# Bucketed attention and two expert stages in one kernel: another order of work for each query tile, and for the passage into the experts

**Profile.** One profiled execution on the slowest core, in us unless ns is written; L12 is line 12 of the kernel. 1 busy time (PEld: TensorE's weight loads), 2 busy tenths in 40 slices (PEclk: granted clock), 3 DMA queues, 4 the chain that ended last, 5 costly groups with the idle time before them and its releaser, 6 DMA issues.

```text
span 789.6 us, 13321 instructions
## 1 busy us (share of the span) xinstructions
PE 747.3 (95%) x4286; PEld 660.5 (84%) x4286; DVE 534.1 (68%) x1092; ACT 437.7 (55%) x784; POOL 167.8 (21%) x223
## 2 busy tenths in 40 slices
PE   6999999999999894999999998999999999999995
PEld 5888889888988783989999997888888888888884
DVE  5998888888888986888888886443354434543312
ACT  4777777777777672677777775332343323433210
POOL 8374443344434524200000000000001000010001
PEclk9999999999999996999999999999999999999999
DMA  4252322223222312856667764423234322442001
GB/s 123 73 170 73 85 68 75 69 71 80 67 68 65 113 45 78 280 187 211 200 207 211 213 208 142 135 85 103 80 117 150 97 91 81 125 142 81 1 0 54
DMA packets 66198, 89.27 MB, mean 113 GB/s; under 512 B 6816, under 2 KB 48736, under 8 KB 66144
## 3 DMA queue, kind: packets, MB, share of 16 engines
q1 hardware_dynamic: 62688, 79.15, 33.5%
q0 software_dynamic: 3456, 9.44, 3.7%
HBM read 74.52 MB, written 6.29 MB: 102 GB/s over the span
## 4 chain that ended last, share of the span: by engine, by line
PE 79%; DVE 11%; issue 4%; ACT 3%; DMA 1%; POOL 0%; DVEq 0%; POOLq 0%; ACTq 0%
PE PTP L1422 25%; PE SP L1422 12%; PE SP L1441 6%; PE PTP L1434 6%; PE OT L1314 6%; PE PTP L1328 6%; PE SP L1286 5%; DVE FR L946 3%; PE SP L1442 3%; PE PTP L1435 3%; DVE AR L967 2%; PE PRB L1222 2%; ACT FR L676 2%; PE PRB L1247 2%; PE OT L1299 2%
## 5 line engine op out<-in xcount | busy, mean ns | idle before, releaser
L890 DVE TENSOR_TENSOR FR<-AR,FR 128x1024 fp32r<-128x1024 f32 (+3 forms) x191 | 181.0, 961 | 152.5 <-ACT FR L718 122.5
L1422 PE MATMUL PTP<-FR 128*128 128x512 f32 x864 | 201.6, 389 | 2.8 <-DVE FR L890 2.8
L1422 PEld LDWEIGHTS PTP<-FR 128*128 128x128 f32 x864 | 162.1, 188 | 36.7 <-issue 3.1
L718 ACT ACTIVATE FR<-AR 128x1024 fp32r<-128x1024 f32 x114 | 118.2, 1052 | 3.2 <-DMA AR<-in_moe_w_dram 3.2
L676 ACT ACTIVATE FR<-PTP 128x768 fp32r<-128x768 f32 x94 | 76.4, 813 | 59.3 <-PE PTP L1328 59.3
L647 POOL DMA_INDIRECT out_dram<-AR x12 | 11.7, 975 | 450.2 <-DVE AR L1194 448.4
L946 DVE TENSOR_TENSOR FR<-PTP,FR 128x384 fp32r<-128x384 f32 x186 | 94.9, 552 | 16.4 <-ACT FR L676 13.7
L1422 PE MATMUL SP<-FR 128*128 128x512 f32 x432 | 103.6, 389 | 0.0
L667 ACT ACTIVATE AR<-SP,AR 128x768 f32<-128x768 f32 x95 | 94.7, 997 | 10.9 <-DVE AR L940 10.8
L1422 PEld LDWEIGHTS SP<-FR 128*128 128x128 f32 x432 | 81.1, 188 | 16.8
L967 DVE TENSOR_REDUCE AR<-SP 128x1 f32<-128x768 f32 x96 | 91.0, 948 | 2.0 <-PE SP L1286 2.0
(11 more groups left out here) (145 smaller groups left out, 926.3 us busy)
## 6 DMA issues: line engine op xcount, KB each, us to landing
AR<-in_moe_w_dram SPq DMA_DIRECT2D x64, 512.0 KB, 4.2
AR<-in_moe_w_a_dram SPq DMA_DIRECT2D x18, 512.0 KB, 3.5
AR<-in_moe_w_b_dram SPq DMA_DIRECT2D x18, 512.0 KB, 3.5
AR<-in_moe_w_out_dram SPq DMA_DIRECT2D x18, 512.0 KB, 4.4
FR<-FR SPq DMA_DIRECT2D x32, 192.0 KB, 2.5
AR<-in_q_dram SPq DMA_DIRECT2D x16, 192.0 KB, 2.5
AR<-in_k_dram SPq DMA_DIRECT2D x16, 192.0 KB, 2.5
AR<-in_v_dram SPq DMA_DIRECT2D x16, 192.0 KB, 2.4
```

The source lines that it names most:

```text
L718: act.activation(ring(c)[0], RAW[c % NRAW], ACT.Copy).then_inc(chunk_hi, 1)
L890: return dve.tensor_tensor(out, a, b, op)
L1422: ins = pe.matmul(ps, l, r, start=first and m == 0, stop=last and m == 2)
```

**Timings so far.**

| | before |
|---|---|
| time, median of 3 | 791.16 us (790.43 to 794.44) |
| the profiled execution: time / span | 791.27 us / 789.6 us |
| one head in the middle of attention (values product to values product) | 219.62 to 237.25 us |
| end of the last attention work on TensorE (chain) | 298.88 us |
| first output product of the first expert (chain) | 326.73 us |
| busy share of the span, PE / DVE / ACT / POOL | 95% / 68% / 55% / 21% |

**Reference program.**

```python
mask = q_bucket[:, :, :, None] == k_bucket[:, :, None, :]     # 6-bit hash of q and k through proj
scores = scale * np.matmul(q, k.transpose(0, 1, 3, 2))        # 2 x 8 heads, 768 x 768, head size 64
scores = np.where(mask, scores, -1000000000.0)
scores = scores - np.max(scores, axis=-1, keepdims=True)
attn = np.exp(scores)
attn = attn / (np.sum(attn, axis=-1, keepdims=True) + 1e-09)
x = np.matmul(attn, v)                                        # laid out as 1536 tokens x 512
e_idx = np.argmax(x @ w_gate, axis=1)                         # one of 8 experts for each token
for e in range(8):
    m = e_idx == e
    y[m] = gate_w[m, None] * eom[m, e, None] * (np.maximum(x[m] @ w1[e], 0.0) @ w2[e])
out = ((y @ w_a) * (y @ w_b)) @ w_out                         # 512 -> 1536 -> 512
```

**Change tried.** In attention, ACT makes the high part of a tile in two instructions of 384 columns (there was one of 768), and the transposes signal each half, so that the low part of a half waits for that half alone. Each of the six tiles of a head gets an order of its own on ACT, DVE and TensorE. The scores take the operands QB, KB first, which need no row move. In the drain, ACT scales the last two groups (DVE did), the rank products come before the second part of the last head's output, and the count product after the token product. DVE makes the rest of the tables in slot 2 (it made them ahead of slot 0), and chunks 5 and on get their low part one slot later, chunks 6 and on their high part one slot later. TensorE gets matmuls whose result nobody reads (`spin`) at the start and in the drain.

```diff
@@ -658,30 +659,64 @@
 
             def step(h, u, t):
                 tau = NQ * h + t
-                if within(tau - 1, 0, TAU_END):
-
-                    ue, te = (u, t - 1) if t else (1 - u, NQ - 1)
-                    c = ue * NQ + te
-                    act.wait_ge(shifts, tau)
-                    need(act, probs_t, tau - 2)
-                    act.activation(PR[te % 2].rearrange("p (b k) -> p b k", b=2), SP[te % 2][:, :, 0:HALF], ACT.Exp, bias=nbs[:, c:c + 1],
-                                   scale=scl[:, c:c + 1], accum_out=rsum[:, c:c + 1]).then_inc(probs, 1)
-                if within(tau - 2, 0, TAU_END):
+
+                def exponential():
+
+                    if within(tau - 1, 0, TAU_END):
+                        ue, te = (u, t - 1) if t else (1 - u, NQ - 1)
+                        c = ue * NQ + te
+                        act.wait_ge(shifts, tau)
+                        need(act, probs_t, 2 * tau - 4)
+                        act.activation(PR[te % 2].rearrange("p (b k) -> p b k", b=2), SP[te % 2][:, :, 0:HALF], ACT.Exp, bias=nbs[:, c:c + 1],
+                                       scale=scl[:, c:c + 1], accum_out=rsum[:, c:c + 1]).then_inc(probs, 1)
+
+                def high_parts():
+
+                    if not within(tau - 2, 0, TAU_END):
+                        return
                     _, _, tl = lagged(h, u, t, 2)
                     g, c = tl // GT, tl % GT
-                    act.wait_ge(probs_t, tau - 1)
                     if c == 0:
 
                         need(act, heads_t, 2 * h + g - 1 if t >= 2 else 2 * h - 2 + g - 1)
-                    act.activation(PTH[g][:, :, c * P:(c + 1) * P].rearrange("p (b j) q -> p b j q", b=2),
-                                   PTP[:, :, 0:GW].rearrange("p b (j q) -> p b j q", j=3), ACT.Copy).then_inc(pt_hi, 1)
-                n, hv, _, _, third = pv_of(h, u, t)
-                if third == GT - 1 and within(hv, 0, NH):
-                    act.wait_ge(heads_t, n + 1)
-                    need(act, fin, n)
-                    act.activation(OTS, OT[:, 0:GW], ACT.Copy).then_inc(heads_ts, 1)
-                if t < 3 and within(h + 1, 0, NH):
-                    copy_qk(h + 1, 1 - u, t)
+                    for b in range(2):
+                        act.wait_ge(probs_t, 2 * tau - 3 + b)
+                        act.activation(PTH[g][:, 3 * b:3 * b + 3, c * P:(c + 1) * P],
+                                       PTP[:, b, 0:GW].rearrange("p (j q) -> p j q", j=3), ACT.Copy).then_inc(pt_hi, 1)
+
+                def group_copy():
+
+                    n, hv, _, _, third = pv_of(h, u, t)
+                    if within(hv, 0, NH):
+                        act.wait_ge(heads_t, n + 1)
+                        need(act, fin, n)
+                        act.activation(OTS, OT[:, 0:GW], ACT.Copy).then_inc(heads_ts, 1)
+
+                def next_qk():
+
+                    if within(h + 1, 0, NH):
+                        copy_qk(h + 1, 1 - u, t)
+
+                if t == 0:
+                    next_qk()
+                    exponential()
+                    high_parts()
+                if t == 1:
+                    exponential()
+                    group_copy()
+                    high_parts()
+                    next_qk()
+                if t == 2:
+                    exponential()
+                    high_parts()
+                    next_qk()
+                if t in (3, 5):
+                    exponential()
+                    high_parts()
+                if t == 4:
+                    exponential()
+                    high_parts()
+                    group_copy()
 
...
             chunk_high(4)
+            act.wait_ge(end_lx, 2)
+            for g in range(2):
+                act.wait_ge(x_st[g], 16 * (NH - 1))
+                act.wait_ge(fin, 2 * NH - 1 + g)
+                for c in range(GT):
+                    ins = act.activation(XF[g][:, c, 0:D], SP[0][:, g, c * D:(c + 1) * D], ACT.Copy, scale=rrec[:, g * GT + c:g * GT + c + 1])
+                ins.then_inc(x_out, 1)
             act.wait_ge(gate_args, 1)
             act.activation(lex, lex, ACT.Exp).then_inc(gate_exps, 1)
             act.wait_ge(gate_args, 2)
             act.activation(eom, osel, ACT.Exp, scale=-1.0).then_inc(gate_exps, 1)
             chunk_high(5)
-            chunk_high(6)
...
-                    if u + 7 < NCE + 6:
-                        chunk_high(u + 7)
+                    if u + 6 < NCE + 6:
+                        chunk_high(u + 6)
...
+                def low_parts():
+
+                    if not within(tau - 3, 0, TAU_END):
+                        return
                     _, _, tl = lagged(h, u, t, 3)
                     g, c = tl // GT, tl % GT
-                    dve.wait_ge(pt_hi, tau - 2)
                     for b in range(2):
+                        dve.wait_ge(pt_hi, 2 * tau - 5 + b)
                         dve.tensor_tensor(PTL[g][:, 3 * b:3 * b + 3, c * P:(c + 1) * P], PTP[:, b, 0:GW].rearrange("p (j q) -> p j q", j=3),
                                           PTH[g][:, 3 * b:3 * b + 3, c * P:(c + 1) * P].bitcast(f32), ALU.subtract).then_inc(pt_lo, 1)
-                if t in (2, 5) and within(h - 1, 0, NH):
-
-                    g = t // 3
-                    n = 2 * h - 2 + g
+
...
+                if t in (0, 1):
+                    shift()
+                    low_parts()
+                    maximum()
+                if t == 2:
+                    reciprocals()
+                    shift()
+                    low_parts()
+                    scaled_group()
+                    maximum()
+                if t == 3:
+                    shift()
+                    low_parts()
+                    maximum()
+                    next_bits()
+                if t == 4:
+                    shift()
+                    low_parts()
+                    next_bits()
+                    maximum()
+                if t == 5:
+                    shift()
+                    low_parts()
+                    reciprocals()
+                    scaled_group()
+                    maximum()
...
-            for c in range(EARLY, 6):
-                chunk_low(c)
+            chunk_low(EARLY)
+
+            def rest_of_tables():
...
+                if u == UNITS:
+                    chunk_low(u + 5)
                 if u < UNITS:
                     if 1 <= u <= 5:
                         copy_tile(2 * u + 1)
-                    if u + 6 < NCE + 6:
-                        chunk_low(u + 6)
+                    if u + 5 < NCE + 6:
+                        chunk_low(u + 5)
                     dve.wait_ge(h_hi, u + 1)
                     relu_low(u % 2, u % 3, h_lo)
+                    if u == 2:
+                        rest_of_tables()
                     e = u // KF
...
+            def spin(n, ps, x):
+
+                for i in range(n):
+                    pe.matmul(ps, x[:, 0:P], x, start=True, stop=True)
+
...
+                zeros = PTH[0].rearrange("p j q -> p (j q)")[:, 0:512]
+                pe.wait_ge(spare_zero, 1)
+                spin(6, SP[1][:, 0, :], zeros)
                 pe.wait_ge(setup, 2)
...
+                def score():
+
+                    if within(tau - 2, 0, TAU_END):
+                        pe.wait_ge(probs, tau - 1)
+                    if not within(tau, 0, TAU_END):
+                        return
                     qc = slice(t * P, (t + 1) * P)
 
-                    for n, (l, r) in enumerate(((QA[u], KA[u]), (QB[u], KB[u]))):
+                    for n, (l, r) in enumerate(((QB[u], KB[u]), (QA[u], KA[u]))):
+                        if t == 0 and n == 1:
+                            pe.wait_ge(qk_ready[u], 64 * ((h >> 1) + 1) - (32 if u == 0 else 0))
+                            if isinstance(h, int) and h == 0:
+                                pe.wait_ge(ka_zero, 2)
+                                pe.wait_ge(first_k_bits, 2)
                         for b in range(2):
                             last = pe.matmul(SP[t % 2][:, b, 0:HALF], l[:, qc], r[:, b * HALF:(b + 1) * HALF], start=n == 0, stop=n == 1)
                     last.then_inc(scores, 1)
-                if t in (2, 5) and within(h - 1, 0, NH):
+
+                def closing():
+
...
+                if t == 0:
+                    next_head()
+                    score()
+                    turn()
+                    values()
+                if t == 1:
+                    score()
+                    values()
+                    turn()
+                    next_head()
+                if t == 2:
+                    score()
+                    closing()
+                    turn()
+                    next_head()
+                    values()
+                if t == 3:
+                    score()
+                    values()
+                    next_head()
+                    turn()
+                if t == 4:
+                    next_head()
+                    score()
```

(116 more changed lines are left out.)

2 lines of the change are left out of this document (removed).

**Estimate beforehand.** The prediction took TensorE to bound attention, so only its issue gaps could be won. It summed 791.2 - 7.5 (attention) - 5.5 (tables and load) - 1.0 (unread matmuls, logits) = 777.2 us and predicted 778 us, between 767 and 789.

**Effect.** Change in run time: -1.5%.

The changed kernel takes 780.26 us (median of 4 runs, 779.76 to 781.36), the kernel before 792.12 us beside it (median of 4, 790.43 to 794.44). The ratio is 0.9846, with a 95% interval of 0.9827 to 0.9864: 11.9 us faster. The profiled execution has a span of 778.1 us, 11.5 us less than before.

What follows compares the result with a forecast made beforehand.

Steps and rivals of the forecast that it cites:

- 6.5 us for the drain: Drain after attention: 5.5 us from moved tables and weight chunks, plus 1.0 us from unread matmuls and earlier logits.
- TensorE sets the pace, so only gaps in what it issues can be won: Attention: TensorE, busy 77.9 of 80 us, was taken as the bound, leaving only its issue gaps to win.
- 0.5 us a head, 7.5 us in all: Attention: the new order fills something over a third of 1.23 us of gaps a head, over 15 heads.
- The 1.23 us of gaps: TensorE gaps in one head: 0.37 us before next q and k transposes, 0.57 before finished group's, 0.29 before a projection.
- The second ACT instruction costs ACT a fixed part, 0.17 us six times a head: Attention, high part: splitting ACT's instruction adds 0.17 us each time, 1.0 us a head if the loop has no slack.
- the strongest rival: Attention: DVE and ACT become the pace, the split adds 15 us, kernel takes 800 us; slower by over 0.5%: chance 0.06.
- 5.5 us for the tables and the load of 5.08 us: Drain: moving tables and ACT's need of the chunk off the path wins 5.5 of 7.4 us.
- The 2.3 us read for the tables: Drain: the rest of the tables, 314.62 to 316.95 us, stood ahead of chunk 4's low part, which released the load.
- 1 us for the unread matmuls and earlier logits: Unread matmuls may keep the clock up in the drain; with the earlier logits they were put at 1 us together.

**Why the prediction was right in its time and wrong in its reason.**

The measured 780.26 us lie inside the forecast of 767 to 789 us and near the 778 us given. That they do is in part luck: the sum had two wrong reasons, and its sizes erred both ways. It had 7.5 us for attention, where 9.5 us came; it had 6.5 us for the drain, where 3.0 us came, with 0.6 us more from the start; and it had no term for the 1.6 us that the rest of the kernel lost. Together that is 14.0 us forecast and 11.5 us less span measured.

**What made the kernel faster.** The main cause is the high part in halves. Before, ACT made the high part of a tile's transposed probabilities in one instruction of 768 columns, which began after all six transposes. DVE, in order and busy for 70.7 of 80 us, stood waiting for it (10.3 us between 40 and 250 us) and then handed on the delay to the maximum, to the scaling of the finished group and so to TensorE. With the halves alone, every order left as it was, the kernel took 783.84 us and a head 17.07 us for 17.59; DVE's wait for the high part was gone. With all of the new order but the high part whole, a head took 17.62 us and the kernel 791.76 us for 792.06: nothing won in attention. (The head tells more than the time here: the changed drain won 3.4 us in that kernel, and stretches at half clock lost 1.7 us in the first two heads and most of 3.8 us behind the drain.) With both, but DVE made to wait for both halves, a head took 17.12 us: of the 0.75 us that the halves bring in the new order, 0.50 come from ACT's two shorter instructions, the first of which starts after three transposes, and 0.25 from DVE's start on one half. On top of the halves the order brings another 0.20 us a head (17.07 to 16.87). Now TensorE sets the pace: it is busy 79.2 of 80 us, for 78.2 with the halves alone, and the chain leaves it only for one step of DVE in a head. Which engine's new order brings the 0.20 us was not tried.

**TensorE sets the pace, so only gaps in what it issues can be won.** This step failed. The high busy share of TensorE (77.9 of 80) hid that its gaps were the end of a loop through ACT and DVE. It also overstated how full TensorE was: after the change it issued 550 matmuls in the same time for 528, 4.2% more, while its busy time rose by 1.6%. When TensorE, ACT and DVE had their new order and only the high part stayed whole, the gaps came back as waits at other places (14.7 us of DVE for the high part, 3.9 us of TensorE for DVE's scaling). With TensorE's order alone the kernel even took 802.18 us. The hint was there: the chain left TensorE once a head for 5.8 us, through ACT and DVE.

**0.5 us a head, 7.5 us in all.** The size was too small: 0.72 us a head, and 9.5 us from the first tile's maximum to the last. It was booked under the order of work, while most of it is the halves' (0.52 us a head by themselves). The 1.23 us of gaps it was taken from were idle times of the weight loads; in the chain of the same head the matmuls themselves stood for 0.05 and 0.26 us at the first two of these places, and not at all at the third.

**The second ACT instruction costs ACT a fixed part, 0.17 us six times a head.** I counted the split only as a cost and built the strongest rival on it (800 us). ACT does not pay that much: two instructions of 0.49 us one behind the other end after 0.87 us, for 0.81 us of the single one, so they cost 0.06 us more and not 0.17. These lines are the changed kernel's timeline; the low part (L992) starts at 213.97 us, while the pair (L684) runs until 214.32 us.

```profile
213.45 0.87 ACT L684 ACTIVATE FR<-PTP 128x384 fp32r<-128x384 f32 x2
...
213.97 1.02 DVE L992 TENSOR_TENSOR FR<-PTP,FR 128x384 fp32r<-128x384 f32 x2
```

The Trainium skill, page "ScalarE: Activation LUTs", section "What ACT_TABLE_LOAD costs", says that ACTIVATEs one behind the other overlap by about 93 ns; the trace agrees, with 0.11 us (0.98 less 0.87). ACT's idle time (60.4 of 80 us busy) was named against the rival, rightly. What was missed is that DVE had little slack (70.7 of 80) and stood waiting for ACT: an instruction more on ACT, which frees DVE sooner, was a good trade here.

**5.5 us for the tables and the load of 5.08 us.** This was the worst size. With the tables ahead of the first expert and the high and low parts of the weight chunks in their old places again, all else as changed, the kernel lost 2.1 us between the last tile's maximum and TensorE's restart in the first expert, and 1.7 us in the medians (781.92 for 780.26 us). The 2.1 us are rough, as three kernels with the changed drain took 47.90, 48.32 and 49.23 us for that stretch; against them it is 1.2 to 2.5 us, all far below 5.5. The 2.3 us read for the tables were too many as well: the first 0.60 us of them, from 314.62 to 315.22 us, is a copy of transposed tokens that stays where it was. The load on the chain was mostly covered: before, ACT stood for it 2.5 us, and TensorE had hidden products and transposes of tokens in hand. A row of the chain says what ended last, not what comes off if it goes. Half clock hid some of it too: before, the first 5 us of the first expert were granted 0.58 and held 21 matmuls, with TensorE never idle, for 36 at full clock in the changed kernel. That the work in hand lasted longer at the lower clock, and so covered more of the load, is an inference.

**1 us for the unread matmuls and earlier logits.** This can't be taken apart with these runs. The whole drain gave 3.0 us, of which the tables and chunks make some 2 us; the start up to the first maximum 0.6 us. In the drain the unread matmuls did not hold the clock (0.50 from 290 to 300 us in the changed kernel), but the first products of the first expert then had it in full; whether that is their doing was not tried. Against these gains stand 1.45 us at the entry of the last stage at a lower clock, for which the sum had no term.

**What to carry to other kernels.**

A busy share of 97% for one engine does not say that it sets the pace: look at whether the chain leaves it at the same place in every round, and at who waits for whom there. Where a nearly full engine waits for a producer that has slack, try to cut the producer's instruction in two, let each half start and signal by itself, and price the cut by a pair in the trace. Here the order of work paid only after that, and on all engines together: without the halves it gained nothing a head, and on TensorE alone it cost 10 us.

**What the runs showed of the hardware.**

- Two ACT instructions of 384 columns, one behind the other, took 0.87 us, less than twice 0.49 us; one of 768 columns took 0.81 us.
- The clock was at 0.57 or 0.58 from 12 to 20 us in four of the eight profiled kernels, and at 1.00 in the other four. Of the four, two have the unread matmuls (the new order with the high part whole, and the changed kernel with tables and chunks as before) and two have not (the changed attention with the start and drain of before, and TensorE's order alone).
- The clock at the entry of the last stage was granted in full before, with TensorE's order alone, with DVE waiting for both halves and with the tables and chunks as before, and partly at half in the changed kernel and in the other three. The wait of TensorE ahead of it was 3.3 us in the changed kernel and 3.1 us before. Half clock there cost the changed kernel 1.45 us (12.61 for 11.16 us). What decides it stays open; no kernel here was made to find out.
- In the last head two small DVE instructions on 12 columns took 2.37 us together, while POOL worked on 1024 columns beside them:

```profile
261.95 2.37 DVE L965 TENSOR_SCALAR AR<-AR 128x12 int32<-128x12 int32 x2
...
262.30 1.91 POOL L618 TENSOR_TENSOR FR<-AR 128x1024 fp32r<-128x1024 f32 x1
```

  TensorE then stood for 2.3 us, as it also did before, and from 266 to 268 us its clock was at half (0.50). That POOL's instruction held DVE up is an inference; it wasn't tested.
